# The first tile's attention on VectorE: softmax weights and running sum in PSUM instead of SBUF

## The chip, the cores and the metric

The kernel runs on one core of a Trainium2 chip. The metric is device time in microseconds (us), the median of several runs. The kernel's engines are PE (TensorE), DVE (VectorE), ACT (ScalarE), POOL (GpSimd) and SP (SyncE, which only issues DMAs).

## What is computed

The reference chains three parts over 8192 tokens (2 batches of 4096) with 192 features:

```
w = softmax(weight_gen, over the 7 taps)                 # [B, S, 8 heads, 7]
x = sum over k of w[.., k] * x_pad[s + k]                # causal, 24 features per head
h = x @ w_in1;  g = where(h > 0, h, exp(min(h, 0)) - 1)  # 192 -> 2048
y = g @ w_out1                                           # 2048 -> 192
h = y @ w_in2;  g = h * clip(h + 3, 0, 6) / 6
out = g @ w_out2
```

## The kernel before, in words

Each of the 128 partitions holds 64 consecutive tokens, and the work goes in 16 tiles of 4 rows per partition (512 tokens). A tile passes the attention, is transposed by PE, and then runs two layers of 16 steps. A step is a hidden block of 128 columns: five matmuls into one of the four PSUM banks `h` (`first_product`, L292 to L300), an activation, and, three steps later, five matmuls that add the block into `acc_main` and `acc_tail` (`second_product`, L309 to L317). Every fp32 operand is split into a high and a low part: ACT rounds the high part, and POOL (mostly) subtracts to get the low one. Layers of neighbouring tiles alternate on PE, so that one tile's attention runs while another's matmuls do.

**The opening.** Nothing can go to PE before the first tile's attention is done. It is `convolve(0, ...)` on DVE. Operations 0 to 5 make the softmax weights in `soft` (224 numbers per partition), with one exponential on ACT (`soften(0)`). Then five products of `x_tile` with one tap's weights (L631, 768 elements per partition; the first one straight into the running sum `conv`), four additions of a product to `conv` (L611), and two last operations that add what POOL has made, 512 elements into `conv` and 256 into `conv_tail` (L621). Taps 5 and 6 are POOL's: two products (L829) and their sum (L831) in `pool_taps`, which lies in `g_full`. DVE's operations wait on one counter, `att`; products and additions alternate, and where one needs the buffer or the result of the one ahead of it, it waits for its end. In this tile operations 7, 8, 9, 11, 13 and 19 need not.

**What sets the order around it.** Each engine runs its own list, in order.
- SP: `gen` and `x_tile` of tile 0, weight chunks 0 and 1, `gen` of tile 1, then chunk 2, which waits for the low parts of chunk 0 (`stage_lo` 4), then `x_tile` of tile 1, which waits for POOL's products and for operation 15 (`att` 17), then chunk 3, which waits for `stage_lo` 8, and so on. A chunk is 384 KB of `stage_out`, 256 KB of `stage_in` and two pieces of 128 KB of `stage_tail`.
- ACT: `soften(0)`, the high parts of chunks 0 and 1 (`cut_weight`, L398), the transposed first tile (`round_x`, L433), and then the steps of the first phase; the first part of chunk 2 is rounded in step 0 of it, after that step's exponential.
- POOL: two memsets and the identity, the two products and their sum, the low parts of chunks 0 and 1 (L806, three of 512 elements and one of 256 for each chunk), then the low part of each hidden block (L812), with the low parts of later chunks in between.
- PE: `turn_x(0)` waits for `att` 20; it makes six transposes (L326, L328). The first product of step 0 waits for `round_x` and for `stage_lo` 4, and that of step 4 for `stage_lo` 8.
- DVE, after the attention: the low parts of the transposed tile (`cut_x`), then the steps of the first phase with the attention of tile 1 in between, all of it in SBUF.

Of the kernel before, what the change touches and what calls it, by code (L numbers as in the profile page):

```python
# [30 lines left out]
ALU = mybir.AluOpType  # L31
ACT = mybir.ActivationFunctionType
AX_X = mybir.AxisListType.X

P = 128
LAG = 3
RING = 4
# [9 lines left out]
def build_program(nc, x, weight_gen, w_in1, w_out1, w_in2, w_out2, out):  # L47
    batch, seq, d_model = x.shape
    heads, taps = weight_gen.shape[2:]
    group = d_model // heads  # L50
# [4 lines left out]
    tile_rows = 512 // P  # L55
    tiles = rows // tile_rows
    cols = tile_rows * P
# [6 lines left out]
    groups = tile_rows * heads  # L64
# [13 lines left out]
    with ExitStack() as ctx:  # L78
        def sb(name, shape, dt=F32):
            return ctx.enter_context(nc.sbuf_tensor(name, shape, dt))  # L80

        def psum(name, shape):
            return ctx.enter_context(nc.psum_tensor(name, shape, F32))

        def sem(name):
            return ctx.enter_context(nc.semaphore(name))
# [16 lines left out]
        soft = sb("soft", [P, tile_rows * heads * taps])  # L103
# [3 lines left out]
        conv = sb("conv", [P, tile_rows, d_model])  # L107
# [22 lines left out]
        pool_taps = [g_full[:, 2 * i:2 * i + 2, :].rearrange("p s c -> p (s c)")[:, 0:tile_rows * d_model]  # L130
                     for i in range(2)]

        h_bank = [psum(f"h{i}", [P, cols]) for i in range(RING)]

        acc_main = [psum(f"acc_main{i}", [P, cols]) for i in range(2)]
        acc_tail = [psum(f"acc_tail{i}", [P, cols]) for i in range(2)]
# [10 lines left out]
        tap_pool = sem("tap_pool")  # L147
        att = sem("att")
        soft_exp = sem("soft_exp")
        x_turned = sem("x_turned")  # L150
        x_hi_ready = sem("x_hi_ready")
        x_ready = sem("x_ready")
# [41 lines left out]

            return ap.rearrange("p (c u k) -> p c u k", c=2, u=2)[:, :, u, :]

        def tap_shares(k):

            rows_k = x_tile[:, k:k + tile_rows, :].rearrange("p r (h g) -> p (r h) g", g=group)
            return rows_k, by_tap(soft[:, :])[:, :, k:k + 1].to_broadcast([P, groups, group])  # L200

        def tail_out(acc):

# [3 lines left out]
        def by_tap(ap):  # L207
            return ap.rearrange("p (g k) -> p g k", k=taps)


        def x_loads(t):
            if isinstance(t, int) and t < 2:
                return 16 * (1 + batch) * (t + 1)
            return 16 * t + 16 * (2 * (1 + batch) - 1)
# [176 lines left out]
        def _(act):  # L391
# [43 lines left out]
            def soften(t):  # L435

                act.wait_ge(att, t * ATT_OPS + 2)
                nc.scalar.activation(soft[:, :], soft[:, :], ACT.Exp).then_inc(soft_exp, 1)
# [46 lines left out]


            soften(0)
            for n in range(8):
                cut_weight(n)
            for part in range(3):  # L490
# [79 lines left out]
        def _(dve):  # L570
            def convolve(t, ops):


                base = t * ATT_OPS

                def need(n):
                    dve.wait_ge(att, base + n + 1)

                logits = by_tap(gen[:, :])
                weights = by_tap(soft[:, :])  # L580
                total = conv[:, :, :].rearrange("p r (h g) -> p (r h) g", g=group)

                def over_taps(ap):
                    return ap.rearrange("p (g o) -> p g o", o=1).to_broadcast([P, groups, taps])

                for n in ops:
                    if n == 0:
                        dve.wait_ge(gen_loaded, 16 * (t + 1))
                        ins = nc.vector.tensor_reduce(soft_max[:, :], logits, AX_X, ALU.max)
                    elif n == 1:  # L590
                        need(0)
                        ins = nc.vector.tensor_tensor(weights, logits, over_taps(soft_max[:, :]), ALU.subtract)
                    elif n == 2:
                        dve.wait_ge(soft_exp, t + 1)
                        ins = nc.vector.tensor_reduce(soft_sum[:, :], weights, AX_X, ALU.add)
                    elif n == 3:
                        need(2)
                        ins = nc.vector.tensor_scalar(soft_sum[:, :], soft_sum[:, :], 1e-9, None, ALU.add)
                    elif n == 4:
                        need(3)  # L600
                        ins = nc.vector.reciprocal(soft_rec[:, :], soft_sum[:, :])
                    elif n == 5:
                        need(4)
                        ins = nc.vector.tensor_tensor(weights, weights, over_taps(soft_rec[:, :]), ALU.mult)
                    else:
                        k, adds = TAP_ORDER[n - 6]
                        if adds:
                            need(n - 2)
                            src = tap[:, k % 2, :].rearrange("p (g e) -> p g e", e=group)
                            if k < taps - 1:  # L610
                                ins = nc.vector.tensor_tensor(total, total, src, ALU.add)  # L611
                            else:

                                need(ATT_OPS - 3)
                                f_ = slice(0, P) if n == ATT_OPS - 2 else slice(P, d_model)
                                dst = conv[:, :, f_] if n == ATT_OPS - 2 else conv_tail[:, :, :]
                                by_row = tap[:, k % 2, :].rearrange("p (r d) -> p r d", d=d_model)
                                if isinstance(t, int) and t == 0:
                                    dve.wait_ge(tap_pool, 3)
                                    by_row = pool_taps[0].rearrange("p (r d) -> p r d", d=d_model)  # L620
                                ins = nc.vector.tensor_tensor(dst, conv[:, :, f_], by_row[:, :, f_], ALU.add)  # L621
                        else:
                            if k == 0:
                                need(5)
                                if isinstance(t, int) and t == 0:
                                    dve.wait_ge(x_cleared, len(starts))
                                dve.wait_ge(x_loaded, x_loads(t))
                            elif k > 2:
                                need(n - 1)
                            dst = total if k == 0 else tap[:, k % 2, :].rearrange("p (g e) -> p g e", e=group)  # L630
                            ins = nc.vector.tensor_tensor(dst, *tap_shares(k), ALU.mult)  # L631

                    ins.then_inc(att, 4 if n == 15 and isinstance(t, int) and t == 0 else 1)

# [161 lines left out]
            dst, src = tail_out(0)  # L796
# [3 lines left out]
        @block.gpsimd  # L800
        def _(pool):
            def cut_weight(n):

                pool.wait_ge(stage_hi, n + 1)
                loaded, hi, lo = weight_part(n)
                nc.gpsimd.tensor_tensor(lo, loaded, hi.bitcast(F32), ALU.subtract).then_inc(stage_lo, 1)  # L806

            def cut_g(q, f):

                slot = f % RING  # L810
                pool.wait_ge(hi_ready, q + 1)
                nc.gpsimd.tensor_tensor(g_lo[:, slot, :], g_full[:, slot, :], g_hi[:, slot, :].bitcast(F32),  # L812
                                        ALU.subtract).then_inc(lo_ready, 1)

            for n, s in enumerate(starts):
                nc.gpsimd.memset(x_tile[s:s + 1, 0:halo, :], 0.0).then_inc(x_cleared, 1)
                pool.wait_ge(x_cleared, n + 1)
            nc.gpsimd.memset(identity[:, :], 0.0).then_inc(id_zero, 1)  # L820
            pool.wait_ge(id_zero, 1)
            nc.gpsimd.affine_select(out=identity[:, :], in_=identity[:, :], compare_op=ALU.not_equal, fill=1.0,
                                    base=0, pattern=[[-1, P]], channel_multiplier=1).then_inc(id_ready, 1)

            pool.wait_ge(att, 6)
            pool.wait_ge(x_loaded, x_loads(0))
            parts = [pool_taps[i].rearrange("p (g e) -> p g e", e=group) for i in range(2)]
            for i in range(2):
                nc.gpsimd.tensor_tensor(parts[i], *tap_shares(taps - 2 + i), ALU.mult).then_inc(tap_pool, 1)  # L829
            pool.wait_ge(tap_pool, 2)  # L830
            nc.gpsimd.tensor_tensor(pool_taps[0], pool_taps[0], pool_taps[1], ALU.add).then_inc(tap_pool, 1)  # L831
            for n in range(8):
                cut_weight(n)
            for q in range(pair):
                cut_g(q, q % steps)
                for n in cuts_at(q):
                    if n < first_late:
                        cut_weight(n)
            with pool.Fori(0, tiles - 2) as t:
                for s in range(pair):  # L840
                    cut_g(pair + t * pair + s, s % steps)
            for s in range(pair - 1):
                cut_g(pair * (tiles - 1) + s, s % steps)
# [21 lines left out]
```

## Time and profile before

| | us |
|---|---|
| median of 3 runs (1269.09 to 1269.19) | 1269.13 |
| the profiled execution's own time | 1269.93 |
| its span | 1268.1 |
| PE busy in the span | 1221.8 |
| DVE busy | 881.1 |
| ACT busy | 712.3 |
| POOL busy | 723.9 |
| first matmul instruction starts at | 29.79 |

The span is the time from the first to the last recorded instruction. Busy shares over the whole span describe the long steady part; a change to the opening is read from the chain of waits in its first microseconds and from the timeline of each engine there.

### The profile page before, as it was taken

What the parts mean: (1) busy time and instruction counts of PE and PEld (TensorE: products, weight loads), DVE (VectorE), ACT (ScalarE), POOL (GpSimd) and SP (SyncE); (2) the same over time, 40 slices, a digit from 0 to 9 for tenths busy, and PEclk for the clock granted to TensorE, in tenths of its full rate; (3) what the DMA queues carried; (4) which work ended last, traced back from release to release, by engine and by line L of the source; (5) the groups of instructions that cost most, each with busy time, mean ns of one, the idle gap of its engine ahead of it and who ended that gap; (6) DMA issues with size and microseconds to landing.
All of it is one profiled execution on the core that took longest, in us unless ns stands there. A gap on an engine that the chain in (4) does not pass through costs nothing.

```text
span 1268.1 us, 16471 instructions
## 1 busy us (share of the span) xinstructions
PE 1221.8 (96%) x5312; PEld 985.0 (78%) x5312; DVE 881.1 (69%) x1207; ACT 712.3 (56%) x1264; POOL 723.9 (57%) x546
## 2 busy tenths in 40 slices
PE   0898999999999999999999999999999999999998
PEld 0576888888888888888888888888888888888886
DVE  6869768585776858678585776958678585775432
ACT  1675565655656555565655656555565655655554
POOL 7795655555555555555555555555555555555554
PEclk9999999999999999999999999999999999999999
DMA  5230000000000100000000000100000000000000
GB/s 155 63 103 20 32 17 31 0 16 31 16 31 0 46 1 16 31 16 31 0 16 31 16 31 0 47 0 16 31 16 31 0 16 31 12 0 13 1 1 25
DMA packets 13871, 31.38 MB, mean 25 GB/s; under 512 B 1316, under 2 KB 7586, under 8 KB 13856
## 3 DMA queue, kind: packets, MB, share of 16 engines
q1 hardware_dynamic: 13856, 31.19, 7.5%
q8 instruction: 8, 0.13, 0.0%
q14 instruction: 7, 0.06, 0.0%
HBM read 24.89 MB, written 6.29 MB: 25 GB/s over the span
## 4 chain that ended last, share of the span: by engine, by line
PE 93%; DVE 4%; POOL 2%; DMA 1%; ACT 1%; issue 0%; SPq 0%; DVEq 0%
PE acc_tail L315 9%; PE h L299 9%; PE acc_main L317 9%; PE h L292 9%; PE h L293 9%; PE acc_main L316 9%; PE h L296 9%; PE h L300 9%; PE acc_main L309 9%; PE acc_tail L310 9%; POOL g_lo L812 1%; DVE tap L631 1%; DVE conv L611 1%; PE acc_main L326 1%; DMA x_tile<-in_x 1%; PE acc_main L339 1%
## 5 line engine op out<-in xcount | busy, mean ns | idle before, releaser
L812 POOL TENSOR_TENSOR g_lo<-g_full,g_hi 128x512 fp32r<-128x512 f32 x511 | 678.5, 1328 | 529.4 <-ACT g_hi L422 529.4
L422 ACT ACTIVATE g_hi<-g_full 128x512 fp32r<-128x512 f32 x512 | 321.5, 628 | 12.5 <-DVE g_full L647 11.4
L411 ACT ACTIVATE pre<-h 128x512 f32<-128x512 f32 x256 | 153.2, 598 | 257.5 <-PE h L300 257.3
L638 DVE TENSOR_SCALAR pre<-h 128x512 f32<-128x512 f32 x240 | 165.9, 691 | 181.9 <-PE h L300 181.8
L408 ACT ACTIVATE pre<-pre 128x512 f32<-128x512 f32 x240 | 152.0, 633 | 238.7 <-DVE pre L638 238.4
L651 DVE SCALAR_TENSOR_TENSOR g_full<-pre,h 128x512 f32<-128x512 f32 x256 | 174.3, 681 | 158.9 <-ACT pre L411 158.8
L315 PE MATMUL acc_tail<-g_lo,out_tail 128*128 128x512 f32 x512 | 204.0, 398 | 10.7 <-POOL g_lo L812 10.6
L292 PE MATMUL h<-feed_hi,in_lo 128*128 128x512 f32 x512 | 205.4, 401 | 0.8 <-ACT feed_hi L433 0.8
L293 PE MATMUL h<-feed_hi,in_hi 128*128 128x512 f32 x512 | 203.4, 397 | 0.0
L299 PE MATMUL h<-feed_tail,in_tail_hi 128*128 128x512 f32 x512 | 203.4, 397 | 0.0
L309 PE MATMUL acc_main<-g_hi,out_lo 128*128 128x512 f32 x512 | 202.9, 396 | 0.0
L317 PE MATMUL acc_main<-g_hi,out_hi 128*128 128x512 f32 x512 | 202.8, 396 | 0.0
L296 PE MATMUL h<-feed_lo,in_hi 128*128 128x512 f32 x512 | 202.4, 395 | 0.0
L300 PE MATMUL h<-feed_tail,in_tail_lo 128*128 128x512 f32 x512 | 202.1, 395 | 0.0
L316 PE MATMUL acc_main<-g_lo,out_hi 128*128 128x512 f32 x512 | 201.8, 394 | 0.0
L310 PE MATMUL acc_tail<-g_hi,out_tail 128*128 128x512 f32 x512 | 201.6, 394 | 0.0
L647 DVE SCALAR_TENSOR_TENSOR g_full<-pre,h 128x512 f32<-128x512 f32 x256 | 173.4, 677 | 8.8 <-ACT pre L405 8.7
L631 DVE TENSOR_TENSOR tap<-x_tile,soft 128x768 f32<-128x768 f32 x94 | 126.9, 1351 | 0.1
L315 PEld LDWEIGHTS acc_tail<-g_lo,out_tail 128*128 128x128 f32 x512 | 96.4, 188 | 38.6 <-POOL g_lo L812 16.0
L611 DVE TENSOR_TENSOR conv<-conv,tap 128x768 f32<-128x768 f32 x79 | 120.7, 1528 | 0.1
L309 PEld LDWEIGHTS acc_main<-g_hi,out_lo 128*128 128x128 f32 x512 | 96.3, 188 | 24.8 <-ACT g_hi L422 1.6
L299 PEld LDWEIGHTS h<-feed_tail,in_tail_hi 128*128 128x128 f32 x512 | 96.9, 189 | 23.9 <-DVE feed_tail L664 0.6
(69 smaller groups left out, 1095.0 us busy)
## 6 DMA issues: line engine op xcount, KB each, us to landing
x_tile<-in_x SPq DMA_DIRECT2D x14, 960.0 KB
result<-o_tile SPq DMA_DIRECT2D x16, 384.0 KB, 2.3
stage_out<-in_moe_w_out SPq DMA_DIRECT2D x8, 384.0 KB, 4.0
stage_in<-in_moe_w_in SPq DMA_DIRECT2D x8, 256.0 KB, 3.2
stage_tail<-in_moe_w_in SPq DMA_DIRECT2D x16, 128.0 KB, 3.6
gen<-in_weight_gen SPq DMA_DIRECT2D x16, 112.0 KB, 2.3
x_tile<-in_x SPq DMA_DIRECT2D x1, 768.0 KB
x_tile<-in_x SPq DMA_DIRECT2D x2, 283.5 KB
```

The lines of the kernel that those rows point to most:

```text
L292: nc.tensor.matmul(bank[:, :], in_lo[:, layer, w], hi[:, :], start=True, stop=False)
L293: nc.tensor.matmul(bank[:, :], in_hi[:, layer, w], hi[:, :], start=False, stop=False)
L296: nc.tensor.matmul(bank[:, :], in_hi[:, layer, w], lo[:, :], start=False, stop=False)
L299: nc.tensor.matmul(bank[:, :], in_tail_hi[:, layer, w], stacked[:, :], start=False, stop=False)
L300: nc.tensor.matmul(bank[:, :], in_tail_lo[:, layer, w], stacked[:, :], start=False, stop=True).then_inc(h_ready, 1)
L309: nc.tensor.matmul(main[:, :], out_lo[:, layer, f, :], hi, start=first, stop=False)
L310: nc.tensor.matmul(tail_[:, :], out_tail[:, layer, f, :], hi, start=first, stop=False)
L315: nc.tensor.matmul(tail_[:, :], out_tail[:, layer, f, :], lo, start=False, stop=last)
L316: nc.tensor.matmul(main[:, :], out_hi[:, layer, f, :], lo, start=False, stop=False)
L317: mm = nc.tensor.matmul(main[:, :], out_hi[:, layer, f, :], hi, start=False, stop=last)
L422: nc.scalar.activation(g_hi[:, f % RING, :], g_full[:, f % RING, :], ACT.Copy).then_inc(hi_ready, 1)
L812: nc.gpsimd.tensor_tensor(g_lo[:, slot, :], g_full[:, slot, :], g_hi[:, slot, :].bitcast(F32), ALU.subtract).then_inc(lo_ready, 1)
```

## The change

The four `h` banks become one PSUM tensor of four banks. For tile 0 only, two regions of it get a second use before the first matmul writes there: the first 224 columns of bank 0 hold a copy of the softmax weights, and banks 1 and 2 together hold the running sum of 768 elements. ACT makes the copy of the weights in a new instruction after `soften(0)`, which waits for operation 5 (`att` 6) and counts `soft_moved`; DVE's first product waits for that. DVE's five products read their weights from PSUM, the first one writes PSUM, the four additions read the sum from PSUM and write it back there, and the last two operations read it there and write `conv` and `conv_tail` in SBUF as before. POOL's products still read the weights in SBUF.

```diff
-        h_bank = [psum(f"h{i}", [P, cols]) for i in range(RING)]
+        h_all = psum("h", [P, RING, cols])
+        h_bank = [h_all[:, i, :] for i in range(RING)]
+
+        soft_first = h_all[:, 0, 0:tile_rows * heads * taps]
+        conv_first = h_all[:, 1:3, :].rearrange("p b c -> p (b c)")[:, 0:tile_rows * d_model]
...
+        soft_moved = sem("soft_moved")
...
-        def tap_shares(k):
+        def tap_shares(k, shares):
 
             rows_k = x_tile[:, k:k + tile_rows, :].rearrange("p r (h g) -> p (r h) g", g=group)
-            return rows_k, by_tap(soft[:, :])[:, :, k:k + 1].to_broadcast([P, groups, group])
+            return rows_k, by_tap(shares)[:, :, k:k + 1].to_broadcast([P, groups, group])
...
             soften(0)
+            act.wait_ge(att, 6)
+            nc.scalar.activation(soft_first, soft[:, :], ACT.Copy).then_inc(soft_moved, 1)
             for n in range(8):
                 cut_weight(n)
...
-                total = conv[:, :, :].rearrange("p r (h g) -> p (r h) g", g=group)
+                if isinstance(t, int) and t == 0:
+                    rows_sum = conv_first.rearrange("p (r d) -> p r d", d=d_model)
+                    shares = soft_first
+                else:
+                    rows_sum, shares = conv[:, :, :], soft[:, :]
+                total = rows_sum.rearrange("p r (h g) -> p (r h) g", g=group)
...
-                                ins = nc.vector.tensor_tensor(dst, conv[:, :, f_], by_row[:, :, f_], ALU.add)
+                                ins = nc.vector.tensor_tensor(dst, rows_sum[:, :, f_], by_row[:, :, f_], ALU.add)
...
                                 if isinstance(t, int) and t == 0:
                                     dve.wait_ge(x_cleared, len(starts))
+                                    dve.wait_ge(soft_moved, 1)
...
-                            ins = nc.vector.tensor_tensor(dst, *tap_shares(k), ALU.mult)
+                            ins = nc.vector.tensor_tensor(dst, *tap_shares(k, shares), ALU.mult)
...
-                nc.gpsimd.tensor_tensor(parts[i], *tap_shares(taps - 2 + i), ALU.mult).then_inc(tap_pool, 1)
+                nc.gpsimd.tensor_tensor(parts[i], *tap_shares(taps - 2 + i, soft[:, :]), ALU.mult).then_inc(tap_pool, 1)
```

## Rows read from the trace of the kernel before

**Rows 1.** The page's part 4: shares of the chain that ended last, by engine.
```profile
PE 93%; DVE 4%; POOL 2%; DMA 1%; ACT 1%; issue 0%; SPq 0%; DVEq 0%
```

**Rows 2.** The chain that ended last, in order of time: start us, us, what.
```profile
9.56 0.96 DVE conv L631
...
28.17 1.49 DVE conv_tail L621
...
29.79 1.09 PE acc_main L326 x4
...
32.09 0.76 PE h L292
32.85 0.43 PE h L293
...
51.46 1.29 POOL g_lo L812
...
70.40 0.50 PE acc_tail L315
70.91 0.23 PE acc_main L316
```

**Rows 3.** Groups by shape, 9 to 30 us: names, shapes, count, busy us, mean ns.
```profile
L631 DVE TENSOR_TENSOR tap<-x_tile,soft 128x768 f32<-128x768 f32 x4 | 8.3, 2098 | 0.1
L611 DVE TENSOR_TENSOR conv<-conv,tap 128x768 f32<-128x768 f32 x4 | 7.9, 1969 | 0.1
...
L831 POOL TENSOR_TENSOR g_full<-g_full 128x768 f32<-128x768 f32 x1 | 2.4, 2400 | 0.1
...
L631 DVE TENSOR_TENSOR conv<-x_tile,soft 128x768 f32<-128x768 f32 x1 | 1.0, 957 | 4.0 <-DMA x_tile<-in_x 4.0
```

**Rows 4.** Groups of DVE's instructions by shape, whole span (same columns).
```profile
L647 DVE SCALAR_TENSOR_TENSOR g_full<-pre,h 128x512 f32<-128x512 f32 x256 | 173.4, 677 | 8.8 <-ACT pre L405 8.7
...
L659 DVE TENSOR_TENSOR feed_lo<-acc_main,feed_hi 128x512 fp32r<-128x512 f32 x16 | 11.1, 692 | 18.4 <-ACT feed_hi L433 18.4
...
L696 DVE TENSOR_TENSOR in_lo<-stage_in,in_hi 128x512 fp32r<-128x512 f32 x2 | 1.4, 680 | 0.0
```

**Rows 5.** Timeline near 61 us, DVE and POOL: start us, us, what.
```profile
60.54 2.01 POOL L806 TENSOR_TENSOR out_lo<-stage_out,out_hi 128x512 fp32r<-128x512 f32 x1
...
61.32 0.67 DVE L647 SCALAR_TENSOR_TENSOR g_full<-pre,h 128x512 f32<-128x512 f32 x1
...
61.92 1.45 DVE L631 TENSOR_TENSOR tap<-x_tile,soft 128x768 f32<-128x768 f32 x1
```

**Rows 6.** Timeline of POOL: two low parts of weights, at their shortest times.
```profile
29.33 0.90 POOL L806 TENSOR_TENSOR out_tail<-stage_out,out_tail 128x256 fp32r<-128x256 f32 x1
...
39.48 1.29 POOL L806 TENSOR_TENSOR in_lo<-stage_in,in_hi 128x512 fp32r<-128x512 f32 x1
```

**Rows 7.** Timeline of the opening: the exponential and the end of the softmax.
```profile
3.69 0.39 ACT L438 ACTIVATE soft<-soft 128x224 f32<-128x224 f32 x1 [1.67 <-DVE soft L592]
...
5.14 0.39 DVE L604 TENSOR_TENSOR soft<-soft,soft_rec 128x224 f32<-128x224 f32 x1
```

**Rows 8.** Timeline of SP: issue of chunk 2 and of tile 1's x.
```profile
23.85 0.33 SPq L228 DMA_DIRECT2D stage_in<-in_moe_w_in  x1
...
26.66 0.33 SPq L247 DMA_DIRECT2D x_tile<-in_x  x1
```

**Rows 9.** Stretches: busy us of PE, PEld, DVE, ACT, POOL; granted clock, DMA share, GB/s.
```profile
24.50:28.50 4.00, 0.00 (x0) 0.00 (x0) 3.81 (x4) 0.00 (x0) 4.00 (x3) 1.00 0.73 232
28.50:31.00 2.50, 1.21 (x6) 1.15 (x6) 1.15 (x1) 0.00 (x0) 1.73 (x2) 1.00 0.85 299
```

**Rows 10.** Timeline of ACT: the first part of chunk 2.
```profile
36.05 0.61 ACT L398 ACTIVATE in_hi<-stage_in 128x512 fp32r<-128x512 f32 x1
```

**Rows 11.** Stretches of 2 us after PE's longest later pause, same columns as Rows 9.
```profile
108.00:110.00 2.00, 0.09 (x1) 0.10 (x1) 1.97 (x5) 1.88 (x5) 2.00 (x2) 0.89 0.00 0
110.00:112.00 2.00, 2.00 (x5) 1.61 (x6) 1.97 (x2) 1.09 (x2) 2.00 (x2) 0.50 0.00 0
```

## The prediction, as put on record before the change ran

> **What bounds the kernel now.** I read the page's chain by engine first [rows 1]: 93% of it is PE, so over most of the span only PE's own work counts, and a change to DVE's work there would bring nothing. What can move the end is the start. I then read the chain in order of time [rows 2]: from 9.56 us, when x has landed, it is DVE's first attention without a gap until 29.65 us (28.17 + 1.49), then PE's transposes from 29.79, the first product at 32.09, and by way of ACT, DVE and POOL (POOL from 51.46) to 70.40, from where it is PE. Whatever the opening gives, all that follows should get, because every later step waits for the one ahead and for nothing at a fixed time, except the landing of transfers.
>
> The groups by shape from 9 to 30 us [rows 3] show why the opening is long. DVE's products of 768 elements take 2098 ns and its additions 1969 ns, but the first, which had hardly met POOL, took 957. POOL's sum of 768 took 2400. Over the whole span a DVE operation of 512 elements takes 677 to 692 ns where one input is in PSUM (L647 with the second input there, L659 with the first) and 680 with both in SBUF and no neighbour (L696) [rows 4]. And at 61 us [rows 5] POOL's subtraction runs from 60.54 to 62.55: L647 with one PSUM input runs inside it in 0.67 us, and L631 with two SBUF inputs, which starts in it, takes 1.45 instead of 0.96. So on this chip the two engines hold each other up when DVE takes two inputs from SBUF, and not when one comes from PSUM.
>
> **The change, part by part.**
>
> *DVE's eleven operations.* Each now has exactly one SBUF input: x beside the weights in PSUM, a product beside the sum in PSUM, POOL's sum beside the sum in PSUM. I price them at their time without POOL. 768 elements: 957 ns [rows 3]. From 680 ns for 512 [rows 4] that is 277 ns per 256 elements, 1.08 ns each, so 512 cost 0.68 and 256 cost 0.40. Nine times 0.957, and 0.68 and 0.40, are 9.69 us. Six of the eleven need not wait for the end of the one ahead; such a start lies 0.07 us before that end (61.32 + 0.67 against 61.92 [rows 5]), which takes 0.4 off. The other starts wait for a semaphore, some 0.02 to 0.08 each, estimated 0.15 in all. That is 9.4 us against 20.1 now (9.56 to 29.65).
>
> *The waits added.* DVE's first product waits for one semaphore more, 0.05 us of issue at most. ACT's copy of 224 numbers costs about 0.39, as its exponential of them does, and can start when operation 5 ends at 5.53 [rows 7]; it is over at about 6.0. The work that hides it is the load of x, until 9.56. Uncovered it would cost its 0.4 us. Behind it on ACT stand the high parts of the weights, which wait for their transfers until about 13 us, so nothing there is late. The operations write PSUM, which no DVE instruction of this trace does, and four read and write the same banks in one instruction. Bounds: nothing (a PSUM input costs nothing [rows 4]) to twice the time per element, 0.83 us for each of four additions, 3.3 us. I take nothing, from the nearest rows, and keep 3.3 for the range. A gain is excluded, since the rows with a PSUM input are not shorter than the others.
>
> *Sum on the path.* 20.1 − 9.4 − 0.05 = 10.65 us: attention ends at 19.0 instead of 29.65, transposes start at 19.15, the first product is ready at 21.45 (32.09 − 10.65).
>
> The trace of before gives DVE no extra time for PSUM [rows 4]. The Trainium skill, "Perfetto Trace Analysis", section Optimizing Scalar/DVE Operations, gives DVE about 60 ns of access overhead on SBUF and about 125 on PSUM. By that an estimate would be eleven times 65 ns, 0.7 us less gain; the trace disagrees for reads and shows no write.
>
> *What is late next.* (1) POOL. Its three operations of 768 would each take about 1.29 + (1.29 − 0.90) = 1.7 us [rows 6], so from 9.58 they end at 14.7, before DVE asks for the sum at 18.0; even at today's 16.6 they would. Then the low parts of chunk 0: 3 × 1.25 + 0.85 = 4.6 us, done at 19.3, ahead of 21.45. It has 2.1 us to spare. Chunk 1 follows at 23.9, and step 4 wants it near 30. (2) Chunk 2. Its issue waits for chunk 0's low parts and moves from 23.85 [rows 8] to 19.35, 4.5 us, while its user moves from 36.05 [rows 10] to 25.4, 10.65 us. From 24.5 to 28.5 the queue moved 4.0 × 232 = 0.93 MB [rows 9], about the chunk's 896 KB; so it lands about 4.7 us after its issue starts, at 24.0, and 1.4 are left. If it landed only together with the x behind it (until 31.0, 7.15 after the issue), it would be 26.5, 1.1 too late. That x is issued 2.8 after chunk 2 starts now [rows 8] and would be at about 21.5, as DVE will long have passed operation 15; it is wanted at 32.2. I take nothing and keep 1.1. (3) In the first phase DVE's attention of tile 1 and POOL's low parts still share SBUF. They keep their cost and move along. POOL works on chunk 1 for up to 2.5 us beside DVE's first softmax operations of tile 1; these have slack.
>
> *PE's clock.* PE's matmuls of the opening are 0.43 us apart at the start and 0.23 after [rows 2], the lower and the upper of its two levels (1.2 and 2.4 GHz), and after the pause near 108 us the granted clock is 0.50 once more, for some 8 matmuls [rows 11], 0.2 us each, 1.6 in all. Both belong to stretches that move as a whole. I take no change, and keep 1.6 either way, as the pause and the drop need not keep their distance.
>
> The total is 10.65 us. The profiled execution takes 1269.93 against a span of 1268.1, and is 0.8 above the median; its span would be 1257.5. From the median, 1269.13 − 10.6 = 1258.5.
>
> **The rivals.**
>
> *A. In-place additions in PSUM run at half speed.* For: reading and writing one bank at once is nowhere in the trace. Against: nothing but the rows with one PSUM input. Gain 10.6 − 3.3 = 7.3, so 1261.8. Near it lies a fixed surcharge per PSUM operation: the fixed part of 957 ns is 957 − 768 × 1.08 = 128 ns, and once more for all eleven is 1.4, so 1259.9.
>
> *B. POOL becomes the bound.* If POOL were slow for another reason than DVE, chunk 0's low parts would come at 23.8 as today; step 0 would wait for them from 21.45, and the gain would be 8.2, or 7.2 with chunk 2 then up to a microsecond late: 1261 to 1262. Against: 1.29 and 0.90 when nothing holds it [rows 6].
>
> *C. Chunk 2 is late by 1.1:* ACT stands in front of it, and the steps behind wait: 1259.6.
>
> *D. Slower.* PSUM could take the weights, read in steps of 7 with 24 repeats, and the writes at several cycles per element. The eleven operations have 7680 elements. The change breaks even when they take 20.1 us, about 2.4 times the 1.08 ns per element; at three times it is 24.9 + 11 × 0.13 = 26.3 us, 6.2 more than today: 1275.3. Against: L647 and L659 read PSUM at full pace, though densely.
>
> *E. It doesn't do what it says:* the holding up goes on, because it comes from x and POOL's reads alone; DVE's products stay at 2.1 us. Then 1269. Against: rows 5.
>
> **How the numbers follow.** The forecast has 0.66, A and its surcharge 0.11, B 0.06, C 0.08, D 0.04, E and partial forms of D near break-even 0.05. The likeliest gives 1258.5. The range takes the clock and the alternation of DVE and POOL below (2.5) and A and B above with a little: 1256.0 to 1262.5; left out are D, E and the outer ends. A measurement can tell about 0.2%, 2.5 us, from no change. Faster by more: all but D and E, 0.91. Within: 0.05. Slower: 0.04.
>
> **What would show it.** Right: DVE's eleven operations at about 0.96, 0.68 and 0.40 us, the last ending near 19.0; POOL's products and sum at 1.7, L806 at 1.3 in the opening; first transposes near 19.15, the first product near 21.45 with no wait for POOL; chunk 2 issued at 19.35 and no pause of ACT ahead of its first part; POOL's stretch near 41 to 60, the same to the microsecond as 51 to 70 now. Wrong: additions well above products (A), PE waiting for POOL's low parts at step 0 (B), ACT waiting for the stage_out transfer after step 0 (C), products at 2 us with POOL quick (D) or slow (E).

## The result and the profile after

The changed kernel takes 1258.72 us (median of 4 runs, 1257.59 to 1259.40), the kernel before 1269.16 beside it: a ratio of 0.9917, interval 0.9899 to 0.9934. The forecast was 1258.5, in a range of 1256.0 to 1262.5. The profiled execution has a span of 1256.6 us and a time of 1258.42.

The chain of the changed kernel, in order of time, as in [rows 2]:

```profile
8.27 3.06 POOL g_full L842 x2
...
20.16 0.77 PE h L297
20.93 0.43 PE h L298
...
39.53 1.29 POOL g_lo L825
...
58.46 0.51 PE acc_tail L320
```

The first product (now L297) is at 20.16 instead of 32.09, and what follows has kept its distance: POOL's stretch starts at 39.53 instead of 51.46 and ends at 58.46 instead of 70.40, 11.9 us earlier each. Of these 11.9, 1.3 are not the change's: x had landed, and the attention began, at 8.25 in this execution and at 9.56 in the one before. Two more profiles of the changed kernel, shown below, have it at 9.60 and 9.87. From the attention's own start to the first product it is 11.91 us after and 22.53 before, so the change gave 10.62.

DVE's and POOL's timelines of the opening (start us, us, instruction):

```profile
8.25 0.96 DVE L644 TENSOR_TENSOR h<-x_tile,h 128x768 f32<-128x768 f32 x1 [2.61 <-DMA x_tile<-in_x]
9.12 1.81 DVE L644 TENSOR_TENSOR tap<-x_tile,h 128x768 f32<-128x768 f32 x2
10.85 0.96 DVE L623 TENSOR_TENSOR h<-h,tap 128x768 f32<-128x768 f32 x1
...
14.58 2.03 DVE L623 TENSOR_TENSOR h<-h,tap 128x768 f32<-128x768 f32 x2
16.70 0.69 DVE L633 TENSOR_TENSOR conv<-h,g_full 128x512 f32<-128x512 f32 x1
17.31 0.41 DVE L633 TENSOR_TENSOR conv_tail<-h,g_full 128x256 f32<-128x256 f32 x1
```

```profile
8.27 3.05 POOL L842 TENSOR_TENSOR g_full<-x_tile,soft 128x768 f32<-128x768 f32 x2 [4.35 <-DMA x_tile<-in_x]
11.40 1.82 POOL L844 TENSOR_TENSOR g_full<-g_full 128x768 f32<-128x768 f32 x1
13.17 1.27 POOL L819 TENSOR_TENSOR in_lo<-stage_in,in_hi 128x512 fp32r<-128x512 f32 x1
...
16.87 0.72 POOL L819 TENSOR_TENSOR out_tail<-stage_out,out_tail 128x256 fp32r<-128x256 f32 x1
```

DVE's products and additions, 2098 and 1969 ns in [rows 3], are all at 0.96; the last two are 0.69 and 0.41. Attention lasts 9.47 us (8.25 to 17.72) instead of 20.1. POOL, which DVE no longer holds up, has its two products in 1.53 each (2.28 before, two in 4.56) and its sum in 1.82 (2400 ns in [rows 3]), and ends chunk 0's low parts at 17.59, 2.6 us before the first product.

One line of this profile misleads. Its chain runs over POOL up to the first product, because that wait is put down to POOL. Here is the same wait in the first of the two repeated profiles of the changed kernel (PE's timeline):

```profile
19.22 1.08 PE L331 MATMUL acc_main<-identity,conv 128*128 128x128 f32 x4 [19.22 <-DVE conv_tail L633]
...
21.51 0.77 PE L297 MATMUL h<-feed_hi,in_lo 128*128 128x512 f32 x1 [0.78 <-POOL in_tail_lo L819]
```

The POOL instruction named belongs to chunk 1, and the product waits for chunk 0, which was complete over 2 us before. The wait is for ACT's rounded x, 2.3 us after the first transposes as before [rows 2]; POOL's instruction merely ended at about that time.

The half-rate stretch near PE's pause [rows 11] has moved with the rest, but it is longer (stretches of 2 us; busy us of PE, PEld, DVE, ACT, POOL, then granted clock, DMA share, GB/s):

```profile
96.00:98.00 2.00, 0.00 (x0) 0.00 (x0) 2.00 (x4) 1.88 (x4) 2.00 (x2) 0.86 0.00 0
98.00:100.00 2.00, 1.94 (x5) 1.55 (x6) 1.94 (x3) 1.26 (x3) 2.00 (x3) 0.50 0.00 0
...
102.00:104.00 2.00, 2.00 (x6) 1.54 (x5) 2.00 (x4) 1.40 (x3) 0.10 (x1) 0.50 0.00 0
```

From the second to the third tile's transposes it is 81.96 us instead of 81.62, 0.34 more, and the rest of the span is 0.1 longer. How much of the 0.34 comes from the longer stretch at the lower level is not shown: in the two repeats that stretch is 3.4 us long, as before, and the distance is still 81.83 and 81.78. The account of the two spans closes: 1268.1 − 1.31 − 10.62 + 0.34 + 0.1 = 1256.6.

### The profile page after: what moved, and what is told of

Read it like the earlier page. It is cut to its first block, busy times and chain, and to the rows that moved or that the text cites. A ratio compares the mean times of both kernels' runs of the same rounds, so it can differ in the third digit from the quotient of the medians.

```text
span 1256.6 us, 16473 instructions
## 1 busy us (share of the span) xinstructions
PE 1222.8 (97%) x5312; PEld 985.9 (78%) x5312; DVE 870.2 (69%) x1207; ACT 713.0 (57%) x1265; POOL 717.5 (57%) x546
## 4 chain that ended last, share of the span: by engine, by line
PE 94%; POOL 3%; DVE 2%; DMA 0%; ACT 0%; issue 0%; SPq 0%; POOLq 0%
PE acc_tail L320 9%; PE h L304 9%; PE acc_main L322 9%; PE h L297 9%; PE h L298 9%; PE acc_main L321 9%; PE acc_main L314 9%; PE h L305 9%; PE h L301 9%; PE acc_tail L315 9%; POOL g_lo L825 1%; PE acc_main L344 1%; PE acc_main L331 1%; DMA x_tile<-in_x 0%; POOL in_lo L819 0%; POOL in_tail_lo L819 0%
## 5 line engine op out<-in xcount | busy, mean ns | idle before, releaser
L297 PE MATMUL h<-feed_hi,in_lo 128*128 128x512 f32 x512 | 205.6, 402 | 0.8 <-POOL in_tail_lo L819 0.8
L644 DVE TENSOR_TENSOR tap<-x_tile,soft 128x768 f32<-128x768 f32 x90 | 118.6, 1318 | 0.0
L322 PEld LDWEIGHTS acc_main<-g_hi,out_hi 128*128 128x128 f32 x512 | 96.6, 189 | 23.4
```

Of the source, the lines that this page charges most:

```text
L297: nc.tensor.matmul(bank[:, :], in_lo[:, layer, w], hi[:, :], start=True, stop=False)
L322: mm = nc.tensor.matmul(main[:, :], out_hi[:, layer, f, :], hi, start=False, stop=last)
```

## The experiments

The changed kernel ran twice more, beside the others.

> The changed kernel itself, beside the three that follow. Both theories expect the attention's eleven DVE operations in 9.5 us from their own start (9.47 in the profile already seen), the first product 11.9 us after that start, and 1257.6 to 1259.5 us in all. It also shows how far the landing of x (8.25 us after, 9.56 before) moves from run to run: if the landing is an accident, it takes either value here; if it comes from the change, it is near 8.25 again.

It took 1259.45 us against 1269.55 for the kernel before. Attention lasted 9.47 us again, from 9.60; the first product came 11.91 us after its start.

> The changed kernel beside these two on the same chip, 1257.6 to 1260 us; every theory expects the same. It gives the spread of the landing of x and of the stretch at the lower clock level near 100 us once more: attention 9.5 us from its own start wherever that lies between 8.2 and 10.6 us.

1259.63 against 1270.51, with x at 9.87 and the first product at 21.78, again 11.91 later. So the landing of x is an accident of the execution; the rival that it came from the change is out. The gain beside the kernel before is 10.1 and 10.9 us in these two comparisons, 10.4 in the first.

**Weights alone, sum alone.** Two kernels with one half of the change each.

```diff
# weights only: the changed kernel, with
-        conv_first = h_all[:, 1:3, :].rearrange("p b c -> p (b c)")[:, 0:tile_rows * d_model]
...
-                    rows_sum = conv_first.rearrange("p (r d) -> p r d", d=d_model)
+                    rows_sum = conv[:, :, :]
```

> Weights in PSUM, running sum in SBUF. Theory (DVE and POOL hold each other up wherever DVE takes two SBUF inputs): the five products take 0.96 us each; the four additions and the last two operations still have two SBUF inputs and are held up, 1.5 to 2.0 us for an addition. Attention lasts 9.5 + 6 x 0.9 = 14.5 us (13 to 15.5) from its own start, the kernel about 1263.5 (1262 to 1265). Rival (only the stepped and repeated reads of x and weights in SBUF were slow): additions 0.96 too, as POOL is out of the way sooner, total 1258 to 1259. Rival (adding in place in SBUF is what was slow): nothing gained, 1269.

```diff
# sum only: the changed kernel, with (declarations of soft_first and soft_moved left out)
-            act.wait_ge(att, 6)
-            nc.scalar.activation(soft_first, soft[:, :], ACT.Copy).then_inc(soft_moved, 1)
...
-                    shares = soft_first
+                    shares = soft[:, :]
...
-                                    dve.wait_ge(soft_moved, 1)
```

> Running sum in PSUM, weights in SBUF as before, no copy on ScalarE. Theory: four additions and the last two operations take 0.96, 0.69 and 0.41 us, four of the five products are held up, 1.5 to 2.1 us each (the first starts with POOL's and takes 0.96). Attention lasts 9.5 + 4 x 1.0 = 13.5 us (12.5 to 14.5), the kernel about 1262.5 (1261 to 1264.5). With e1 the two excesses over 9.5 us add up to about the 10.6 that both together remove. Rival (the stepped reads alone): products slow, but no gain from the additions, above 1266. Rival (in-place additions in SBUF alone): all of the gain, 1258 to 1259.

Weights only: 1263.23 us, ratio 0.9949 (0.9933 to 0.9966). Sum only: 1262.53, ratio 0.9943 (0.9927 to 0.9960). Groups by shape from 9 to 24 us, first weights only, then sum only:

```profile
L622 DVE TENSOR_TENSOR conv<-conv,tap 128x768 f32<-128x768 f32 x4 | 5.7, 1436 | 0.1
L643 DVE TENSOR_TENSOR tap<-x_tile,h 128x768 f32<-128x768 f32 x4 | 3.7, 950 | 0.1
...
L841 POOL TENSOR_TENSOR g_full<-x_tile,soft 128x768 f32<-128x768 f32 x2 | 3.0, 1544 | 6.8 <-DMA x_tile<-in_x 6.8
```

```profile
L639 DVE TENSOR_TENSOR tap<-x_tile,soft 128x768 f32<-128x768 f32 x4 | 7.1, 1798 | 0.1
L837 POOL TENSOR_TENSOR g_full<-x_tile,soft 128x768 f32<-128x768 f32 x2 | 4.6, 2300 | 6.1 <-DMA x_tile<-in_x 6.1
L619 DVE TENSOR_TENSOR h<-h,tap 128x768 f32<-128x768 f32 x4 | 3.8, 956 | 0.1
```

In each, the kind of operation with one SBUF input is at 950 to 956 ns and the other kind is held up, and POOL's products are long only where DVE's products read two inputs from SBUF. Both rivals that blame one kind of operation by itself fall. But my expectation that the two excesses add up to 10.6 us missed: attention lasted 12.80 us (14.5 expected, in a range of 13 to 15.5) and 12.87 us (13.5 expected), 3.3 and 3.4 over 9.47, 6.7 together. Holding up is not a fixed price per operation: the additions take 1436 ns here and 1969 in the kernel before, the products 1798 against 2098. It is not that POOL has run out of work, either. With the weights alone POOL works with hardly a pause until 27.61 us, and the attention ends at 23.34. The timeline of that run shows how the two engines take turns (DVE and POOL, start us, us, instruction):

```profile
13.69 2.41 POOL L843 TENSOR_TENSOR g_full<-g_full 128x768 f32<-128x768 f32 x1
14.46 0.95 DVE L643 TENSOR_TENSOR tap<-x_tile,h 128x768 f32<-128x768 f32 x1
15.33 1.58 DVE L622 TENSOR_TENSOR conv<-conv,tap 128x768 f32<-128x768 f32 x1
16.06 1.99 POOL L818 TENSOR_TENSOR in_lo<-stage_in,in_hi 128x512 fp32r<-128x512 f32 x1
```

The product with one SBUF input (14.46) runs its 0.95 us inside POOL's sum. The addition behind it, with two, ends at 16.91, 0.81 us after POOL's sum ends at 16.10, and POOL's next instruction takes 1.99 us instead of 1.27. So a held-up operation waits for what is left of POOL's instruction, and a free operation ahead of it uses up part of that wait: the three additions behind a free product last 1.28, 1.58 and 1.05 us, the one straight behind another addition 1.83. No run tests this reading by itself. Doing either half gives 7.2 to 7.3 of the 10.6 us; the second half adds 3.3 to 3.4.

**POOL held back, everything in SBUF.**

```diff
# the kernel before, with
-            pool.wait_ge(att, 6)
+            pool.wait_ge(att, 18)
```

> The kernel before, all of it in SBUF, but POOL begins its two products only when DVE's operation 15 has ended. Theory: with POOL idle the nine operations of 768 elements take 0.96 us each although nothing lies in PSUM; then DVE waits for POOL's three (1.5 + 1.5 + 1.8 = 4.9 us) and its last two operations, with two SBUF inputs beside POOL's low parts, are held up to 1.3 and 1.0. Attention lasts 8.3 + 4.9 + 2 = 15.5 us, chunk 0's low parts end 17.7 to 18.5 us after its start and set the first product, against 22.5 in the kernel before: 1269.1 - 4.5 = 1264.5 (1263.5 to 1266; chunk 2, issued that much later, may cost up to 1 more). Rival (the operations are slow because of where their operands lie, not because of POOL): they stay at 2.0 us, and POOL's delay comes on top, 1274 or more.

1267.54 us against 1269.55, ratio 0.9982 (0.9972 to 0.9992). Its groups by shape from 9 to 28 us:

```profile
L611 DVE TENSOR_TENSOR conv<-conv,tap 128x768 f32<-128x768 f32 x4 | 3.8, 953 | 0.1
L631 DVE TENSOR_TENSOR tap<-x_tile,soft 128x768 f32<-128x768 f32 x4 | 3.7, 955 | 0.1
...
L621 DVE TENSOR_TENSOR conv<-conv,g_full 128x512 f32<-128x512 f32 x1 | 1.6, 1634 | 5.1 <-POOL g_full L831 5.1
L621 DVE TENSOR_TENSOR conv_tail<-conv,g_full 128x256 f32<-128x256 f32 x1 | 1.5, 1477 | 0.0
```

This is the clearest of them: with POOL idle, operations wholly in SBUF take 953 to 955 ns. PSUM is not faster; it only keeps DVE out of POOL's way. The size missed, 2.0 us gained where 4.5 were expected. The last two operations, beside POOL's low parts, took 1.63 and 1.48 (1.3 and 1.0 expected), so DVE's end and not POOL's low parts set the first product, 18.96 us after the attention's start against 22.53 in the kernel before. And chunk 2 was late: ACT waited 1.0 us for it, and of the 3.6 us 3.0 were left at the second transposes. Its issue on SP and the part of ACT that waits for it:

```profile
28.43 0.33 SPq L228 DMA_DIRECT2D stage_in<-in_moe_w_in  x1
```

```profile
34.10 0.63 ACT L398 ACTIVATE in_hi<-stage_in 128x512 fp32r<-128x512 f32 x1 [1.01 <-DMA stage_out<-in_moe_w_out]
```

So ACT starts 5.67 us after the chunk's issue started, where the prediction had it landed after 4.7. This accounts for the profiled execution, which at 1266.30 is among the fastest of the ten (1266.15 to 1268.76); that the median gained only 2.0 us stays in part open.

**POOL made late in the changed kernel.**

```diff
# behind POOL's sum; the results are read by nobody
+            for i in range(3):
+                pool.wait_ge(tap_pool, 3 + i)
+                nc.gpsimd.tensor_tensor(pool_taps[1], pool_taps[0], pool_taps[0], ALU.add).then_inc(tap_pool, 1)
```

> The changed kernel with three more sums of 768 elements on POOL behind the first, whose result nobody reads: 3 x 1.8 = 5.4 us, so chunk 0's low parts end 5.4 us later. Theory: in the changed kernel they end 2.6 us before the first product could start (17.59 against 20.16), so the first product comes 2.8 us late, the attention itself still takes 9.5 us, as nothing of DVE's shares SBUF reads with POOL, and chunk 2, issued 5.4 us later and wanted 2.8 later, is late by 1 to 2 us more: 1258.9 + 3 to 5 = 1262 to 1264. Rival (POOL's low parts were never near the path): no change, 1259. Rival (POOL's reads hold DVE up even with one SBUF input): attention longer than 10.5 us.

1261.26 us against 1259.63 for the changed kernel beside it. The wait of PE's first product, and that of ACT for chunk 2, from their timelines:

```profile
22.89 0.80 PE L297 MATMUL h<-feed_hi,in_lo 128*128 128x512 f32 x1 [2.88 <-POOL out_tail L819]
```

```profile
28.96 0.63 ACT L403 ACTIVATE in_hi<-stage_in 128x512 fp32r<-128x512 f32 x1 [2.26 <-DMA stage_out<-in_moe_w_out]
```

The three sums took 4.56 us, not 5.4 (each adds one buffer to itself). The first product came 14.0 us after the attention's start, 2.1 late, and now POOL's `out_tail` of chunk 0 is rightly named. The attention itself stayed at 9.47. ACT then waited 2.3 us for chunk 2, 6.1 us after its issue at 22.86. The second transposes came 54.7 us after the attention's start, against 51.0: 3.7 late, as the theory has it. The total is only 1.6 later, below the 3 to 5 expected. The profiles show where most of the difference is. Here the half-rate stretch fell at 32 to 36 us and not at 100, and from the second to the third transposes it was 81.48 us instead of 81.78. After these the rest of the span is 1114.4 us instead of 1115.4, for which the cause is open (last section).

**The copy made long.**

```diff
-            nc.scalar.activation(soft_first, soft[:, :], ACT.Copy).then_inc(soft_moved, 1)
+            for i in range(16):
+                if i:
+                    act.wait_ge(soft_moved, i)
+                nc.scalar.activation(soft_first, soft[:, :], ACT.Copy).then_inc(soft_moved, 1)
...
-                                    dve.wait_ge(soft_moved, 1)
+                                    dve.wait_ge(soft_moved, 16)
```

> The changed kernel with its copy of the weights on ScalarE made 16 times, each waiting for the one ahead. Theory: one copy with its wait is 0.42 us (0.36 and a semaphore), hidden under the load of x; sixteen end at 5.6 + 16 x 0.42 = 12.3 us and stick out of the load, which ends between 8.2 and 10.6. DVE's attention starts at 12.4 and still lasts 9.5 us, all behind it is 1.8 to 4.1 us later (2.5 from an x at 9.9): 1261.5 to 1263. So a copy costs nothing until some ten of them stand in line, and the change's own copy has 2 us and more of cover. Rival (the copy is already on the path in the changed kernel): fifteen more would cost 15 x 0.42 = 6.3 us, 1266.

1261.28 us, a little below what was expected. The kernel before took 1269.06 beside it, so the gain is 7.8 us, where the changed kernel had 10.1 to 10.9: the sixteen copies cost 2.3 to 3.1. They were not run beside the changed kernel itself.

```profile
5.52 6.25 ACT L497 ACTIVATE h<-soft 128x224 f32<-128x224 f32 x16 [1.48 <-DVE soft L619]
9.97 3.04 POOL L845 TENSOR_TENSOR g_full<-x_tile,soft 128x768 f32<-128x768 f32 x2 [6.21 <-DMA x_tile<-in_x]
11.97 0.96 DVE L647 TENSOR_TENSOR h<-x_tile,h 128x768 f32<-128x768 f32 x1 [6.49 <-ACT h L497]
```

A copy is 0.39 us. x was there at 9.97, DVE started at 11.97, behind the sixteenth copy, and the first product came 11.91 us after that. The single copy ends about 6.0, and in the profiles the attention, which waits for x, began no earlier than 8.25: the copy costs nothing.

**Tile 1 too.** The chain from 39.5 to 58.5 us is POOL's, held up by tile 1's attention. `acc_main` 0 and `acc_tail` 0 are free there from the first transposes' last read to the second transposes. Tile 1's weights and sum are put into them (operation 5 writes the weights there directly, without a copy), once on top of the change and once alone.

```diff
-        acc_main = [psum(f"acc_main{i}", [P, cols]) for i in range(2)]
-        acc_tail = [psum(f"acc_tail{i}", [P, cols]) for i in range(2)]
+        acc_both = [psum(f"acc{i}", [P, 2, cols]) for i in range(2)]
+        acc_main = [acc_both[i][:, 0, :] for i in range(2)]
+        acc_tail = [acc_both[i][:, 1, :] for i in range(2)]
...
+        acc_flat = acc_both[0][:, :, :].rearrange("p b c -> p (b c)")
+        conv_second = acc_flat[:, 0:tile_rows * d_model]
+        soft_second = acc_flat[:, tile_rows * d_model:tile_rows * (d_model + heads * taps)]
...
+                elif isinstance(t, int) and t == 1:
+                    rows_sum = conv_second.rearrange("p (r d) -> p r d", d=d_model)
+                    shares = soft_second
...
-                        ins = nc.vector.tensor_tensor(weights, weights, over_taps(soft_rec[:, :]), ALU.mult)
+                        ins = nc.vector.tensor_tensor(by_tap(shares) if isinstance(t, int) and t == 1 else weights,
+                                                      weights, over_taps(soft_rec[:, :]), ALU.mult)
```

> The changed kernel, and tile 1's attention treated likewise: DVE's operation 5 writes its weights straight to PSUM, and weights and running sum lie in acc_main 0 and acc_tail 0, which are free until the second transposes. Theory: the stretch in which POOL set the chain (39.5 to 58.4 us in the changed kernel's profile, subtractions at 1.98 instead of 1.30) loses its waits. DVE's operations of tile 1 take 0.96, POOL's 1.30, and the second transposes come at about 51.5 us (50 to 53) after a start at 8.3, instead of 59.3; what is late next is chunk 4, whose issue waits for chunk 2's low parts, by about 2 us. The kernel takes about 1251.7 (1249.5 to 1254). Rival (POOL is saturated in this stretch by its own work, 24 subtractions of 1.25): under 3 us gained, 1256 to 1259. Rival (the gain is given back at the pause of PE near 96 us, where DVE is full): the second transposes come earlier, the total does not.

> The kernel before, with tile 1's attention in PSUM and tile 0's left in SBUF. Theory: what the two treatments give adds up, since tile 0's sets the start and tile 1's the stretch to the second transposes: these come 32.9 us after the first as in the kernel with both, instead of 41.4, while the first stay at 29.8. The kernel before is 1269.2 to 1270.5 on these chips, so 1260.7 to 1262 (9.3 us less, what tile 1 gave on top of the change). Rival (the later stretch gains only because the earlier start changes how transfers and the lower clock level fall): less than 5 us gained, above 1265.

Both tiles: 1250.36 us, ratio 0.9846 (0.9829 to 0.9862), 9.3 us better than the changed kernel beside it. Tile 1 alone: 1260.43 us against 1269.06, ratio 0.9930 (0.9913 to 0.9946), 8.6 us, just under the 1260.7 to 1262 expected. Groups by shape between the opening and the second transposes, with tile 1 in PSUM, and in the changed kernel:

```profile
L834 POOL TENSOR_TENSOR g_lo<-g_full,g_hi 128x512 fp32r<-128x512 f32 x11 | 14.4, 1308 | 4.6 <-ACT g_hi L432 4.5
L653 DVE TENSOR_TENSOR tap<-x_tile,acc 128x768 f32<-128x768 f32 x6 | 5.7, 945 | 0.0
L632 DVE TENSOR_TENSOR acc<-acc,tap 128x768 f32<-128x768 f32 x5 | 4.8, 958 | 0.0
```

```profile
L825 POOL TENSOR_TENSOR g_lo<-g_full,g_hi 128x512 fp32r<-128x512 f32 x10 | 16.4, 1641 | 5.4 <-ACT g_hi L427 5.4
L644 DVE TENSOR_TENSOR tap<-x_tile,soft 128x768 f32<-128x768 f32 x6 | 9.3, 1544 | 0.0
L623 DVE TENSOR_TENSOR conv<-conv,tap 128x768 f32<-128x768 f32 x5 | 8.5, 1699 | 0.0
```

POOL's subtractions of hidden blocks take 1.31 us instead of 1.64, DVE's products and additions of tile 1 0.95 and 0.96 instead of 1.54 and 1.70. From the first to the second transposes it is 32.8 us with both tiles and 32.3 with tile 1 alone, against 41.4. The gain therefore does not need the earlier start, and the later distance to the third transposes does not give it back (81.4 and 81.9 us, 81.6 in the kernel before). The two gains add up to within 1.2 us (10.4 and 8.6 singly, 20.2 together). In the profiled executions of both tile 1 runs about 1 us of the gain lies behind the third transposes, where nothing was edited (last section), and is not the treatment's. PE is busy 30.74 of the 30.80 us from 21.7 to 52.5, so the saturated POOL of the one rival is not there, and no wait for chunk 4 shows, which I had expected.

## Why the prediction held, and where it was off

**The mechanism**, that DVE with two SBUF inputs and POOL hold each other up, stood on the rows at 61 us [rows 5]; the experiment with POOL held back shows it from the other side, without PSUM, and the one with POOL late shows that a busy POOL does DVE no harm once each operation has one SBUF input. The Trainium skill, "SBUF — State Buffer", section Who interferes with whom, has VectorE's second SBUF input come through the read port that it shares with GpSimd, and an instruction with one SBUF input not contend. The traces agree: 945 to 958 ns for 768 elements with one SBUF input, while POOL's products of 1.53 us run beside it.

**The sum on the path.** 9.4 us of attention were forecast and 9.47 measured; 10.65 us gained, 10.62 measured from the attention's start to the first product. That the median, 1258.72, lies within 0.3 us of the forecast is in part luck, as the gain beside the kernel before varied from 10.1 to 10.9 us. The PSUM surcharge was taken as nothing, and is: an addition that reads and writes the same banks takes 956 ns, against 957 in SBUF. Rival A and its surcharge fall, and so does the estimate of 65 ns for each operation. D and E fall with the same rows. D's break-even was mis-worked: with the fixed 0.13 us per operation that its dearer case uses, the eleven take 20.1 us at 2.25 times the 1.08 ns per element and not at 2.4. Nothing else rests on it.

**POOL** has 2.6 us to spare, 2.1 were forecast; its own durations were 1.53, 1.53 and 1.82 where 1.7 each was worked out. Rival B needs POOL to be 2.6 us later, and the run with it later shows B's path.

**Chunk 2** is the step that was mis-sized. The prediction had it land 4.7 us after its issue, read from the bytes moved up to 28.5 us [rows 9]. The kernel before already had a better row: the chunk's last part, issued at 25.38, with its KB and the us from issue to landing,

```profile
stage_out<-in_moe_w_out SPq DMA_DIRECT2D x1, 384.0 KB, 4.0
```

which puts the landing at 29.4, 5.5 us after the chunk's issue at 23.85 [rows 8]. The two runs where ACT waits for it show 5.67 and 6.10. In the changed kernel the issue starts at 17.61, the last part is issued at 19.14 and lands 4.0 us later, and its user starts at 24.13: 1.0 us is left. The two repeats have 0.9 and 0.6 left, where the prediction had 1.4. Bytes of a queue on which x follows right behind don't tell which transfer they belong to. Rival C was nearer than its 1.4 us of slack let it seem.

**The clock** was to stay as it was. In the opening it did: the first products are 0.43 us apart for 5.5 us in both profiles and 0.23 to 0.25 after (the granted clock is printed as 1.00 there, so this is read from the spacing alone). Near 100 us the stretch at the lower level was longer in the first profile and not in the repeats; the distance from the second to the third transposes grew by 0.2 to 0.3 us, inside the 1.6 that were kept for the clock.

## What to carry to other kernels

When DVE and POOL operations take about twice their shortest time side by side, as the 2.10 and 0.96 us here, look for DVE operations with two SBUF inputs. Moving one input to a PSUM bank that is not yet in use freed both engines here, and the banks of a later stage are free during an opening. Count the gain from the resource, not from the operations: two halves of such a fix overlap. After it, follow each transfer whose issue waits for the engine that was freed: issue and user do not move by the same amount. Read its landing from its own row, not from the queue's bytes.

## What the runs showed that was not expected

- The landing of x: over eleven profiles of these kernels x let the attention start anywhere between 8.25 and 10.54 us. One profile against another is off by up to 2.3 us for this alone, so openings were compared from the attention's own start.
- The distance between the transposes of neighbouring tiles in the loop alternates between 75.69 and 75.87 us in some profiles (before, the changed kernel's three, weights only, sixteen copies) and between 75.66 and 75.77 in others (sum only, POOL held back, POOL late, both with tile 1 in PSUM). Over the loop this is 1 us: from the third transposes to the end 1115.3 to 1115.4 against 1114.3 to 1114.4. Nothing in the loop was edited, and its cause stays open. So about 1 us between two profiled executions of the two groups is this and not an edit. With one profile of most kernels it is not shown whether it goes with the kernel, and so is in the medians, or with the execution.
- Where the granted clock falls to 0.50 moves from kernel to kernel: about 109 to 113 us in the profile before, 97 to 104 in the first profile of the changed kernel and 99 to 103 in its two repeats, 32 to 36 with POOL late, and with POOL held back or both tiles in PSUM nowhere ahead of the last microseconds. From the second to the third transposes all of these take 81.4 to 82.0 us, so the matmuls at half rate are mostly covered there by DVE, which is full.
